# Attention and two feed-forward layers on one core: another order of TensorE's transpositions within a pair of heads

## What was changed

In each pair but the first, TensorE's order is changed in three places: the products of block 0 of the first head go behind groups 3 and 4, group 6 goes ahead of the products of block 1, and the transposition of phi goes behind the products of block 3. The orders of the other engines stay as they are.

```diff
                 tile_scores(m, par, 3)
                 if not final:
                     tr_q(m + 1, old)
-                value_part(n, 0, 0)
                 prob_transposes(n, old, 3)
                 prob_transposes(n, old, 4)
+                value_part(n, 0, 0)
                 tile_scores(m, par, 2)
                 value_part(n, 1, 0)
                 if not final:
@@ -684,14 +684,14 @@
                 prob_transposes(n, old, 5)
                 tile_scores(m, par, 1)
                 tile_scores(m, par, 0)
+                prob_transposes(n, old, 6)
                 value_part(n, 0, 1)
-                prob_transposes(n, old, 6)
                 value_part(n, 1, 1)
                 value_part(n, 0, 2)
                 value_part(n, 1, 2)
-                tr_phi(m)
                 value_part(n, 0, 3)
                 value_part(n, 1, 3)
+                tr_phi(m)
                 prob_transposes(m, par, 0)
                 value_part(n, 0, 4)
                 value_part(n, 1, 4)
```

## What the kernel has to compute

```python
scores = scale * np.matmul(q, k.transpose(0, 1, 3, 2))
scores = np.where(causal, -1000000000.0, scores)
scores = scores - scores.max(-1, keepdims=True)
a = np.exp(scores)
a /= a.sum(-1, keepdims=True) + 1e-09
local = np.matmul(a, v)
q_p = phi(q)                       # where(x > 0, x, exp(x) - 1) + 1
mem_out = einsum(q_p, M_prev) / (einsum(q_p, z_prev) + 1e-06)
attn = g * mem_out + (1 - g) * local
x = (silu(attn @ w_gate) * (attn @ w_val)) @ w_out
h = x @ w_in
out = (h * sigmoid(1.702 * h)) @ w_out2
```

## The kernel as it stood

| what | value |
|---|---|
| median of three runs | 1067.29 us (1067.19 to 1067.44) |
| the profiled execution: its own time | 1067.62 us |
| the profiled execution: span of the trace | 1065.8 us |
| TensorE busy, matmuls | 1034.5 us, 97% |
| VectorE busy | 561.9 us, 53% |
| ScalarE busy | 571.0 us, 54% |
| TensorE, VectorE and ScalarE busy in 30 us of attention (140 to 170 us) | 29.07, 25.81 and 25.85 us |
| mean granted clock of TensorE | 0.994 |

### Its profile

How to read it: one execution, slowest core, us unless ns; L and a number is a source line. 1 busy time by engine, 2 the same in 40 slices (tenths; PEclk the granted TensorE clock), 3 DMA queues, 4 the chain that set the end, 5 groups by cost and what they waited for, 6 DMA issues and landing times.

```text
span 1065.8 us, 18710 instructions
## 1 busy us (share of the span) xinstructions
PE 1034.5 (97%) x6136; PEld 966.1 (91%) x6136; DVE 561.9 (53%) x1233; ACT 571.0 (54%) x1280; POOL 447.6 (42%) x434
## 2 busy tenths in 40 slices
PE   4999999999999999999999999999999999999998
PEld 3888888888999999999999999999999988888886
DVE  6888888888975454444653434355233242222221
ACT  4788888897665353443633333376555753233332
POOL 6778778898584141351633301164422750000000
PEclk9999999999899999999999999999999999999999
DMA  7222322320112312124343333124543554344442
GB/s 170 60 53 62 69 49 54 69 47 1 56 53 99 129 61 92 47 90 162 116 144 99 111 105 97 52 104 136 181 158 135 164 191 143 98 126 126 127 127 66
DMA packets 128051, 107.33 MB, mean 101 GB/s; under 512 B 66672, under 2 KB 121968, under 8 KB 127856
## 3 DMA queue, kind: packets, MB, share of 16 engines
q1 hardware_dynamic: 125392, 101.75, 31.6%
q10 hardware_dynamic: 2592, 4.72, 1.3%
HBM read 68.69 MB, written 37.75 MB: 100 GB/s over the span
## 4 chain that ended last, share of the span: by engine, by line
PE 82%; DVE 6%; ACT 5%; issue 5%; DMA 1%; DVEq 1%; ACTq 0%; SPq 0%
PE psum L561 26%; PE psum L563 25%; PE psum L562 25%; PE psum L596 2%; ACT prob L1210 2%; PE psum L624 2%; DVE pT_l L921 2%; DVE prob L930 1%; PE psum L537 1%; ACT pT_h L1186 1%; DMA wo_raw<-in_moe_w_out_dram 1%; ACT qlast_h L1172 1%; DVE xop L1011 1%; DVE negmax L930 0%; ACT wop L1222 0%
## 5 line engine op out<-in xcount | busy, mean ns | idle before, releaser
L561 PE MATMUL psum<-xop,wop 128*128 128x384 f32 x840 | 282.1, 336 | 1.9 <-DVE g_ring L1046 1.4
L563 PE MATMUL psum<-xop,wop 128*128 128x384 f32 x840 | 281.5, 335 | 0.0
L562 PE MATMUL psum<-xop,wop 128*128 128x384 f32 x840 | 281.5, 335 | 0.0
L1017 DVE TENSOR_TENSOR hh<-hs,hh 128x384 fp32r<-128x384 f32 x168 | 111.8, 675 | 200.5 <-ACT hh L1322 200.3
L1322 ACT CAST hh<-hs 128x384 fp32r<-128x384 f32 x168 | 85.9, 513 | 212.0 <-PE psum L563 204.5
L561 PEld LDWEIGHTS psum<-xop,wop 128*128 128x128 f32 x840 | 158.5, 189 | 3.1 <-issue 3.1
L562 PEld LDWEIGHTS psum<-xop,wop 128*128 128x128 f32 x840 | 158.5, 189 | 0.0
L563 PEld LDWEIGHTS psum<-xop,wop 128*128 128x128 f32 x840 | 158.4, 189 | 0.0
L1558 POOL TENSOR_TENSOR wop<-wst,wop 128x512 fp32r<-128x512 f32 x60 | 80.5, 1361 | 89.8 <-ACT wop L1222 89.7
L561 PE MATMUL psum<-wo,hh 128*128 128x512 f32 x288 | 112.1, 389 | 0.1
L562 PE MATMUL psum<-wo,hh 128*128 128x512 f32 x288 | 112.1, 389 | 0.0
(11 more groups left out here) (154 smaller groups left out, 2049.9 us busy)
## 6 DMA issues: line engine op xcount, KB each, us to landing
hid<-v_ring SPq DMA_DIRECT2D x168, 192.0 KB, 1.9
hs<-hid SPq DMA_DIRECT2D x168, 192.0 KB, 2.4
wst<-in_moe_w_in_dram SPq DMA_DIRECT2D x10, 512.0 KB, 4.6
out_dram<-yo ACTq DMA_DIRECT2D x18, 256.0 KB, 3.1
q_in<-in_q_dram SPq DMA_DIRECT2D x32, 128.0 KB, 2.3
k_in<-in_k_dram SPq DMA_DIRECT2D x32, 128.0 KB, 2.4
v_in<-in_v_dram SPq DMA_DIRECT2D x32, 128.0 KB, 2.3
wo_raw<-in_moe_w_out_dram SPq DMA_DIRECT2D x16, 256.0 KB, 3.6
```

The source lines that it names most:

```text
L561: nc.tensor.matmul(dst, ah, bh, start=start, stop=False, skip_group_check=True)
L562: nc.tensor.matmul(dst, ah, bl, start=False, stop=False, skip_group_check=True)
L563: return nc.tensor.matmul(dst, al, bh, start=False, stop=stop, skip_group_check=True)
L1017: nc.vector.tensor_tensor(hh[:, slot, 1], hs[:, slot], hh[:, slot, 0], ALU.subtract).then_inc(hh_lo, 1)
```

## A guess before measuring

A loop through TensorE, VectorE and ScalarE was taken to bound the attention stage. Phi behind block 3 adds 0.4 to 0.7 us per pair, likeliest 0.55, over 15 pairs 8.2 us: slower, 1075.5 us, range 1068.5 to 1080.

## On the chip

The kernel now needs 0.74% more time.

The changed kernel took 1075.11 us (median of four, 1074.87 to 1076.03) against 1067.37 us for the kernel before beside it: 7.7 us slower, ratio 1.0074 with a 95% interval of 1.0056 to 1.0091. The profiled execution took 1075.23 us, with a span of 1073.4 us.

The account below looks back on a forecast made before the run.

Parts of the forecast that it names:

- A loop through three engines bounds the stage: Attention stage: bound by a loop through three engines, not TensorE's work alone; TensorE waits 0.40 us before the small scores.
- Block 3 is paced by VectorE, so group 6 transposed earlier brings nothing: Block 3's products start right after VectorE's low halves of group 6; VectorE's order is untouched, so that end stays.
- Phi costs 0.55 us between block 3 and group 0: TensorE, behind block 3: phi's five transpositions no longer fill a wait and put an estimated 0.55 us before group 0.
- ScalarE's copy of group 0 comes 0.7 us later, and 0.2 us of that vanishes: ScalarE copies phi before group 0, whose copy begins 0.7 us later; some 0.2 us may vanish in VectorE's other waits.
- The forecast of 8.2 us in 15 pairs, not given back behind them: Whole stage: likeliest 0.55 us per pair, 8.2 us over 15 pairs; the TensorE-bound work that follows doesn't give it back.
- Four fewer changes between transpositions and other matmuls are worth 0.1 us apiece: TensorE, each pair: four switches between transpositions and other matmuls removed, worth perhaps 0.1 us apiece.
- the wait ahead of the small scores: TensorE before the small scores: switches saved ahead of them only lengthen its 0.40 us wait for VectorE's row maxima.
- its rival, faster by such savings: Block 3 gets operands earlier, phi costs nothing, saved switches bring 0.2 us per pair: 1064.3 us; faster by over 0.2%: 0.09.
- The path: Behind block 3: ScalarE copies phi before group 0, so phi's later transposition makes group 0's copy 0.7 us later.

## Afterwards

### Why the prediction was right

**The main cause.** The transposition of phi moved from ahead of the products of block 3 (`value_part` 3) to behind them. With that move alone the kernel took 1075.85 us against 1068.15; with everything but that move it took 1068.04. Ahead of block 3 TensorE must wait anyway until VectorE has made the low half of transposed group 6 (`prob_transposes` 6). Phi filled that wait, and ScalarE could copy it as soon as it was free. Behind block 3, phi leaves a bare wait of 0.60 us and adds 0.54 us before group 0 (`prob_transposes` 0): 1.30 us from block 3 to group 0 instead of 0.76. A pair is three links on TensorE, read from starts in one pair of each trace, and only this one grew. From a group 0 to the small scores behind it (`tile_scores` 1 and 0) it took 10.09 us before and after, and from there to block 3 4.74 before and 4.71 after. So a pair takes 16.11 us instead of 15.56.

**A loop through three engines bounds the stage: right.** The prediction read this from TensorE's 0.40 us wait for row maxima ahead of the small scores. It is 0.41 us in the changed kernel. Transposing k twice just ahead of it, 0.55 us more TensorE work per pair, left the pair at 15.56 us and the total at 1068.04 against 1067.60 us, within the noise.

**Block 3 is paced by VectorE, so group 6 transposed earlier brings nothing: right.** Block 3 starts 4.71 us after the small scores, 4.74 before, each time some 0.05 us after VectorE's low half of group 6 ends. When VectorE made that half earlier, in the changed kernel, block 3 came at 4.23 us and 0.45 us of the pair came back.

**Phi costs 0.55 us between block 3 and group 0: right**, 0.54 measured. The prediction made it from the two rows of transpositions, 0.71 for five less 0.60 for four.

**ScalarE's copy of group 0 comes 0.7 us later, and 0.2 us of that vanishes: sizes a little off, the difference right.** It came 0.61 us later (6.74 us after the small scores against 6.13): ScalarE started it 0.53 us after phi's copy, not the full 0.62 that the prediction added. The pair grew by 0.55, so less than 0.1 us vanished. That the two errors cancel is luck.

**The forecast of 8.2 us in 15 pairs, not given back behind them: right in the main.** The whole kernel lost 7.7 us, and the last pair's group 0 and the end of the span were both 7.6 us late. That the total is so near the forecast is in part luck. In the two traces 14 pairs lost 8.5 us, 0.8 more than at 0.55 each, since the last two lost 1.9; the changed kernel's second pair stood 1.2 us earlier, where TensorE's granted clock from 27 to 30 us was 1.00 against 0.68. The prediction had neither.

**Four fewer changes between transpositions and other matmuls are worth 0.1 us apiece: not borne out.** With the regrouping of groups 3, 4 and 6 kept and phi put back, which leaves two of the four savings, the kernel took 0.9999 of the time before (0.9989 to 1.0009). That alone could be the loop hiding a gain, but TensorE's own rows show none: from the first large scores to the transposition of group 5 it took 5.21 us before (185.25 to 190.46) and 5.20 after (189.70 to 194.90). Nor did the wait ahead of the small scores lengthen, as the prediction had it: 0.40 us before, 0.41 after. The term did not enter the sum, since the prediction held that the waits swallow it, but its rival, faster by such savings, rested on it.

**The path was named too narrowly.** The prediction let the delay run through ScalarE's order, phi's copy ahead of group 0's. With both engines taking group 0 first, group 0 was on time (5.47 us after the small scores) and the kernel still took 1076.86 us, 16.12 us per pair. VectorE then waited for scores that TensorE makes behind phi, and for the later copies of ScalarE, which still had phi's copy ahead of them. Several links, not one, are tied at this point; no run parts them further.

That TensorE stands idle with phi's operands ready (GpSimd had made them at 193.97 and VectorE had read the bank they go to by 199.48, and the wait ends at 200.62) is what the Trainium skill states in "TensorE: Matmul & The Clock Gate", section "The mechanism": matmuls start and end in program order. The trace agrees.

The Trainium skill's "Perfetto Trace Analysis", section "Identifying the Most-Contended Engine", warns that matmul busy time does not measure well how close one is to roofline. The run with k transposed twice agrees: busy time rose by 0.82 us in 30 us and the pace did not change, so 29.07 busy us of 30 before were no limit.

### What to carry to other kernels

Where an engine that takes its work in a fixed order waits for another at a fixed place in its loop, the independent work ahead of that place is a filler. Moved behind the place it can cost its full length, as here, where the links behind depended on it, whatever it tidies. Before regrouping, find the waits whose ends don't move with your change (here VectorE's low half of group 6, 4.7 us after the small scores in both traces) and see what now stands in front of them. Price a microsecond of an engine by its place: the same 0.55 us of transpositions (of k or of phi, made a second time) was free ahead of one wait and cost 0.24 us per pair ahead of the other; phi's own, moved behind that other wait, cost 0.55.

### What the runs showed that was not expected

Fewer changes between transpositions and other matmuls saved nothing that the trace can show, although single rows behind a transposition look dearer. The step from such a row to the next is longer, 0.20 us against 0.12 for the same shape (191.77 to 191.97 to 192.09 in the changed kernel). It is no price of transpositions alone: behind scores the same shape shows 0.23 us against 0.11 (189.01 to 189.24 to 189.35 in the kernel before). Nor did transpositions joined behind those of q come closer together: the step from q's five to the next run was 0.60 us after the change (190.59 to 191.19), and 0.52 us before to the products that then followed (186.14 to 186.66).
